# Chunked attention with two FFNs: dense-stage attention placed 10 places later, first block normalized on ScalarE, weight splits spread over a step

**Trace summary.** The page is one execution under the profiler, slowest core; times in us unless marked ns, Lnnn a source line. Parts: engine busy times, 40 slices in busy tenths (PEclk is TensorE's granted clock), DMA queues, the critical chain, the costliest instruction groups (busy, mean ns, idle before and its releaser), DMA issues.

```text
span 1154.4 us, 18184 instructions
## 1 busy us (share of the span) xinstructions
PE 1135.4 (98%) x6314; PEld 977.1 (85%) x6314; DVE 858.3 (74%) x1694; ACT 611.6 (53%) x1369; POOL 422.4 (37%) x379
## 2 busy tenths in 40 slices
PE   8799999999999999999999999999999999999998
PEld 5698989999988888888888888888888888888887
DVE  6577665666688888958889687979578887677663
ACT  5466666666644444744457454447444465444352
POOL 3778422222254463034550244620245511344300
PEclk9899999999999999999999999999999999999999
DMA  8776434455323422425224234224243233312231
GB/s 153 149 167 163 100 94 89 92 155 124 83 69 101 142 73 74 147 71 176 77 74 135 83 108 146 73 73 146 73 147 96 87 112 108 98 62 62 72 119 64
DMA packets 188658, 122.30 MB, mean 106 GB/s; under 512 B 107671, under 2 KB 160407, under 8 KB 188567
## 3 DMA queue, kind: packets, MB, share of 16 engines
q1 hardware_dynamic: 187344, 120.91, 37.7%
q10 hardware_dynamic: 1223, 0.23, 0.1%
HBM read 104.60 MB, written 16.52 MB: 105 GB/s over the span
## 4 chain that ended last, share of the span: by engine, by line
PE 92%; POOL 2%; DVE 2%; ACT 1%; DMA 1%; issue 1%; SPq 1%; ACTq 0%; DVEq 0%; POOLq 0%
PE psum L915 32%; PE psum L873 23%; PE psum L875 22%; PE psum L849 7%; PE psum L788 2%; PE psum L811 2%; PE psum L801 2%; PE psum L779 1%; PE psum L778 1%; POOL weights L615 1%; DMA arena_raw<-in_mem_k_dram 1%; PE psum L717 1%; DMA result<-in_moe_w_in_dram 0%; POOL weights L607 0%; ACT weights L1116 0%
## 5 line engine op out<-in xcount | busy, mean ns | idle before, releaser
L915 PE MATMUL psum<-weights 128*128 128x512 f32 (+1 forms) x1680 | 419.4, 385 | 0.2 <-ACT ffn L1060 0.2
L915 PEld LDWEIGHTS psum<-weights 128*128 128x128 f32 x1680 | 315.1, 188 | 59.2 <-ACT ffn L1060 0.5
L1421 DVE TENSOR_TENSOR arena_raw<-psum,arena_raw 128x512 f32<-128x512 f32 (+1 forms) x200 | 135.2, 676 | 99.9 <-PE psum L915 97.4
L875 PE MATMUL psum<-g_hi,weights 128*128 128x384 f32 (+1 forms) x640 | 181.4, 361 | 0.0
L627 POOL TENSOR_TENSOR arena_raw<-arena_raw 128x256 f32<-128x256 f32 x40 | 33.6, 840 | 385.2 <-DMA arena_raw<-in_moe_w_in_dram 229.2
L875 PEld LDWEIGHTS psum<-g_hi,weights 128*128 128x128 f32 x640 | 115.1, 188 | 9.7
L849 PE MATMUL psum<-arena,weights 128*128 128x384 f32 x576 | 121.9, 348 | 0.0
L658 POOL TENSOR_TENSOR arena_raw<-arena_raw,ffn 96x512 f32<-96x512 f32 x56 | 65.9, 1178 | 148.2 <-DVE ffn L1335 148.2
L620 POOL TENSOR_TENSOR weights<-arena_raw,weights 128x512 fp32r<-128x512 f32 x60 | 86.3, 1452 | 89.1 <-ACT weights L1091 89.0
L873 PE MATMUL psum<-weights,g_hi 128*128 128x512 f32 x384 | 118.2, 389 | 0.0
L875 PE MATMUL psum<-g_lo,weights 128*128 128x384 f32 (+1 forms) x320 | 113.4, 354 | 0.0
(11 more groups left out here) (124 smaller groups left out, 1969.6 us busy)
## 6 DMA issues: line engine op xcount, KB each, us to landing
arena_raw<-in_moe_w_out_dram SPq DMA_DIRECT2D x160, 256.0 KB, 4.0
arena_raw<-in_moe_w_in_dram SPq DMA_DIRECT2D x80, 256.0 KB, 3.1
arena_raw<-in_k_dram SPq DMA_DIRECT2D x31, 240.0 KB
arena_raw<-in_v_dram SPq DMA_DIRECT2D x30, 240.0 KB
arena_raw<-x_scratch SPq DMA_DIRECT2D x3, 2048.0 KB, 10.1
arena_raw<-in_q_dram SPq DMA_DIRECT2D x31, 192.0 KB
out_dram<-result SPq DMA_DIRECT2D x5, 1024.0 KB, 5.1
result<-in_moe_w_in_dram SPq DMA_DIRECT2D x16, 256.0 KB, 4.1
```

The costliest lines, as they stand in the source:

```text
L875: last = nc.tensor.matmul(acc[c][:, 0:n], w[:, piece], g, start=start, stop=stop)
L915: last = nc.tensor.matmul(bank_of[bank][:, 0:width(i)], w[:, k * P:(k + 1) * P], x[:, k, :], start=(k + t == 0), stop=(k == 1 and t == 2))
L1421: return nc.vector.tensor_tensor(to[:, 0:w], bank_of[bank][:, 0:w], other[:, 0:w], ALU.add)
```

**Timings so far.**

| | before |
|---|---|
| median of 3 runs | 1154.55 us (1154.49 to 1154.99) |
| the profiled execution | 1156.27 us, span 1154.4 us |
| TensorE matmul busy | 1135.4 us, 98% of the span |
| VectorE busy | 858.3 us, 74% |
| ScalarE busy | 611.6 us, 53% |
| GpSimd busy | 422.4 us, 37% |
| chain of work that ended last, by engine | PE 92%, POOL 2%, DVE 2%, ACT 1%, DMA 1%, issue 1% |

**Computes.**

```python
# attention: q, k, v (4, 8, 768, 64); chunks of 32 rows, 16 rows of context left, 8 right, 8 memory rows
for c in range(nc):
    k_full = concat([mem_k, k[l_start:r_end]]); v_full = concat([mem_v, v[l_start:r_end]])
    scores = scale * (q_c @ k_full.T)
    a = exp(scores - max(scores)); a = a / (sum(a) + 1e-9)
    out[c] = a @ v_full
x = out as (3072, 512)
h = x @ w_in;  r = maximum(h, 0); x = (s * r * r + b) @ w_out          # first FFN, 512 -> 2048 -> 512
h = x @ w_in2; out = (h / (1 + exp(-1.702 * h))) @ w_out2              # second FFN, the same sizes
```

**Change tried.** FIRST_PLACE goes from 24 to 34, so each job from number 5 on comes 10 places later on every engine, and so do those parts of job 4 that are inside the loop. What job 4 has ahead of the loop stays there and is kept from being done again (`n > FIRST`). Its normalization goes from GpSimd to ScalarE: the first half ahead of the loop, the second in step 2 at place 22. GpSimd's split of w_in stands at place 0 of a step as before, that of w_out at place 12 instead of place 0. The result copies of step LAG of the later tiles stand at place 3 instead of 0 on ScalarE and VectorE. On VectorE the splits for the stage that follows stand at place 19 instead of 8, and GpSimd's first sum for that stage in step 11 instead of 10.

```diff
-FIRST_PLACE, STRIDE = 24, 36
+FIRST_PLACE, STRIDE = 34, 36
@@ GpSimd
-                    if mm == 0 and f + EARLY < NF:
-                        split_w_in(f + EARLY)
-                    if mm == 0 and f + CAST < NF:
-                        split_w_out(f + CAST)
                     for pos in range(24 * (NF * mm + f), 24 * (NF * mm + f + 1)):
+                        if pos % 24 == 0 and mm == 0 and f + EARLY < NF:
+                            split_w_in(f + EARLY)
+                        if pos % 24 == 12 and mm == 0 and f + CAST < NF:
+                            split_w_out(f + CAST)
                         for half in range(2):
                             n = job_at(pos - 22 - 10 * half)
-                            if there(n):
+                            if there(n) and n > FIRST:
                                 normalize(n, half)
                     if mm == M0 - 1:
-                        if f == 10:
+                        if f == 11:
                             sum_x2(0)
@@ ScalarE
+            def normalize(n, half):
+                act.wait_ge(inv_ready, 2 * nth(n) - 1 + half)
+                for h in range(4 * half, 4 * half + 4):
+                    last = nc.scalar.activation(probs[:, n % 2, h, :], probs[:, n % 2, h, :], ACT.Copy,
+                                                scale=inv_total[:, n % 2, h:h + 1])
+                last.then_inc(probs_ready, 1)
@@ ScalarE, main program
             split_w_out_hi(2)
+            normalize(FIRST, 0)
             act.wait_ge(table_loaded, 1)
...
-                    if f == LAG and mm:
-                        copy_result(mm - 1, 0)
-                        copy_result(mm - 1, 2)
                     for place in range(24):
+                        if step == 2 and place == 22:
+                            normalize(FIRST, 1)
+                        if place == 3 and f == LAG and mm:
+                            copy_result(mm - 1, 0)
+                            copy_result(mm - 1, 2)
@@ VectorE, attention_at
-                    if there(n):
+                    if there(n) and n > FIRST:
                         mask_and_max(n, hp)
...
-                    if there(n):
+                    if there(n) and (half or n > FIRST):
                         invert(n, half)
@@ VectorE, main program
-                        if place == 0 and f == LAG and mm:
+                        if place == 3 and f == LAG and mm:
                             copy_result(mm - 1, 1)
                             copy_result(mm - 1, 3)
                         attention_at(24 * step + place)
                         if place == 8:
                             split_g_lo((step - 1) // NF, (step - 1) % NF)
+                        if place == 19:
                             if mm == M0 - 1:
                                 if f in X2_STEPS:
                                     split_x2_lo(0, X2_STEPS[f])
```

**Effect.** The edit cost 2.2% of the run time.

The changed kernel takes 1180.23 us (median of 4 runs, 1178.8 to 1181.89) beside 1154.77 us before: ratio 1.0219, 95% interval 1.0201 to 1.0237. It is slower by 25 us, where 7 us of gain were forecast.

A forecast was written before the change was run, and what follows sets the result against it. The prediction took TensorE to bound the dense stage. A net 4.9 us at the start and 2 us from the new phase sum to about 6.9 us, less a little: 1148.0 us, range 1144.8 to 1151.8.

The forecast's parts named there:

- TensorE's two waits of 1.97 and 2.86 us for GpSimd at the start go, and most of the clock loss: Steps 2 to 3, first steady block's normalization: both GpSimd waits, 4.8 us, and 1 us of about 1.4 us clock loss go.
- The start as a whole: Start of the dense stage: 4.8 us of waits plus 1 us of clock, less 0.9 us at the score, gains 4.9 us.
- The score's wait grows from 2.1 to about 3 us: Start, TensorE's score: reached near 43.8 us, q and k ready about 46.9 us, so the 2.1 us wait becomes about 3.
- VectorE's reciprocal and four pieces of about 0.3 us put the normalization's end near 44.9 us: Start, ScalarE: normalization begins when the reciprocal ends at 43.6 us; four pieces at about 0.3 us end near 44.9 us.
- The new phase moves VectorE's and GpSimd's late copies apart; 2 of 4 us: Later TensorE waits, 1.05 us for GpSimd and 3.0 us for VectorE: 2 of 4 us go, since new meetings can arise.
- The strongest way to slower: ScalarE's in-order wait for the reciprocal, 1157.5 us: ScalarE's wait delays nonlinearities over several steps and later attention runs into splits: about 1157.5 us; slower given chance 0.05.
- The other half of that way: The attention, ending 10 places later, runs into the splits for the second product; part of the 1157.5 us case.
- The sum of 6.9 us of gain: Whole kernel: 4.9 us at the start plus 2 us from the new phase, about 6.9 us, less a little.

The follow-up runs named there:

- the kernel with the full sums: The changed kernel at FIRST_PLACE 36, job 4's normalization behind ScalarE's copies of q and k, GpSimd's first sum in step 10: 1148.99 us.

**Why the prediction was wrong.**

The main cause of the loss: moving the jobs from place 24 to 34 puts ScalarE's copy of x (the result of the attend, TensorE's product of the probabilities with v), 3 places behind that attend, directly behind an operation of ScalarE that waits in order for TensorE. A step has 24 places and jobs come every 36, so each job meets the step at one of two places, 12 apart. With 24 the attend stands at place 0 or 12 and its copy at 3 or 15, after those waits. With 34 the attend stands at 22 or 10 and the copy at 1 or 13, just behind ScalarE's g split at place 0 (it makes the high part of g, the operand of the second product) and its nonlinearity at place 12, which wait until TensorE has ended its current product. The copy starts up to 2.2 us after the attend has ended, VectorE's copy follows, and the next transposes of probabilities wait, mostly twice a job, 0.2 to 0.6 us each. A job then takes 11.1 us from attend to attend instead of 9.85, with the lost overlap of matmuls in it. With the copy of x put 2 places earlier, and nothing else, the time fell from 1180.23 to 1151.67 us; with all other edits kept and the jobs at place 33, where only every other job's copy stands behind such a wait, it was 1167.31 us; at 32, 24 and 36, where none does, 1149.14, 1148.62 and 1150.31 us.

Point by point:

- "TensorE's two waits of 1.97 and 2.86 us for GpSimd at the start go, and most of the clock loss": right. Neither is there, and the clock from 54 to 58 us is 1.00. Not foreseen was a new wait of 1.3 us for VectorE's copy at 50 us. The start as a whole was forecast to gain 4.9 us; with the move of the normalization alone in the kernel before, 4.5 us were gained.
- "The score's wait grows from 2.1 to about 3 us": right in size, 2.73 us, and in part by luck: q and k were ready at 45.0 us instead of the forecast 46.9, and TensorE came to them at 42.3 us instead of 43.8.
- "VectorE's reciprocal and four pieces of about 0.3 us put the normalization's end near 44.9 us": the four pieces took 1.28 us, as estimated, but the reciprocal ended at 41.9 us, not 43.6, and they at 43.3.
- "The new phase moves VectorE's and GpSimd's late copies apart; 2 of 4 us": this is the step that failed. It looked only at the places where the old phase waited and gave the new one a credit, without laying the new phase over each engine's fixed operations at places 0, 8, 12 and 15. Instead of -2 us the phase cost about 32 us (1180.23 beside 1148.62 us with the jobs back at 24; 1188.51 beside 1155.82 us in the kernel before with the place alone moved). The waits that the credit was counted on, 4 us in all, did shrink to 1.5 us with the jobs at the old place, so it was the other edits that took them away, not the phase.
- "The strongest way to slower: ScalarE's in-order wait for the reciprocal, 1157.5 us": ScalarE's order was the right place to look and the wait the wrong one. A wait of the start is paid once; the one that mattered comes with each of 27 jobs. The other half of that way, the attention's end running into the splits for the second product, would show in the two waits of 1.5 and 1.4 us at 328 and 338 us, whose cause was not traced; beside 32 us they are small.
- The sum of 6.9 us of gain: all other edits at the old place gave 0.9935, about 7 us, but this is not that forecast come true. The 6.9 us held 2 us for the phase, and without them the working gives 4.9. About 4.5 us is the normalization, by the run with that alone; and at the old place the score waited 4.5 us, not 3, with a granted clock of 0.50 behind it. That the sizes agree is luck.

Lateness itself was no cause in either direction: the kernel before with its jobs at place 36 took 1155.84 us (ratio 1.0002, 0.9993 to 1.0011). What remains open: whether VectorE's own order makes the 5.5 us of waits that stay at 34 with the copy of x earlier, and which of the smaller edits makes the other 2.7 us, if they are there at all: the intervals of the two runs touch.

**What to carry to other kernels.**

When periodic work is woven into a loop of another period, look at where the work falls in the loop, turn after turn: here 24 and 36, the same place but for a multiple of 12, differed by 1.7 us, and one place, from 32 to 33, cost 18 us. For each place to be tried, list on every in-order engine what stands ahead of the operation that releases the bottleneck, and ask what that waits for; a copy that frees the next step goes ahead of an operation that waits for the bottleneck engine. A move that ends a wait at the start is worth its wait once, a collision in the period is paid in every turn, so the steady part is looked at first. Waits mostly of 0.2 to 0.6 us, 55 of them, were 24 us, and TensorE's busy time grew by 8.5 us beside them, about 0.17 us for each wait more than before (an estimate).

**What the runs showed of the hardware.**

Here VectorE's operations with two inputs in the state buffer, the cores' working memory, were held up by GpSimd's whole instructions. Next to a normalization and two sums of 128x960 on GpSimd (2.24 and 2.40 us), a split of 128x384 (the low part of g) that takes 0.6 us took 3.56 us and the gate behind it (s * r * r of the first FFN) 2.37 us, and each ended 0.4 us behind a sum. With those sums cut to an eighth of their columns, the two took 1.35 and 0.62 us. With each sum cut into four pieces of 0.7 us, the split took 3.32 us: it ended 0.4 us behind the third piece, and the fourth took 1.00 us. So the turn can pass between two pieces that follow each other, but it did not at the first two.

The Trainium skill, "SBUF — State Buffer", section "Who interferes with whom", says that a VectorE instruction with two inputs in that memory contends with a GpSimd instruction that reads it, and that this contention is an exclusive lock. The trace agrees: the split and the gate ended only 0.4 us after a GpSimd instruction did, and the fourth piece grew by 0.3 us.

A stall of TensorE can cost twice: in the kernel with the full sums, after a wait of 3.15 us for VectorE, its granted clock from 317 to 322 us was 0.66, and with the sums cut and the wait gone it was 1.00. In the steady part of the changed kernel (130 to 300 us), with waits of 0.2 to 0.6 us twice a job, it stayed at 1.00.
